# Ones-products moved, logits taken in twos, and pieces of g placed one per step, in an attention and two-MoE kernel

## The chip, the cores and the metric

One core of one Trainium2 chip runs the whole program. Its engines are TensorE (PE, and PEld for its weight loads), VectorE (DVE), ScalarE (ACT), GpSimd (POOL) and SyncE (SP), which only issues transfers here. The metric is the device time of one execution in microseconds (us), lower is better; several executions are timed and the median is quoted.

## What is computed

```
attention, per batch (2) and head (8), seq 768, head size 64:
  bucket(x) = the 6 sign bits of x @ proj
  scores = q k^T / 8 where bucket(q) == bucket(k), else -1e9
  x = softmax(scores) @ v                          -> 1536 tokens x 512
first MoE, 8 experts x 4 slots = 32 slots:
  logits = x @ phi
  d = softmax of logits over the tokens;  slot_input = d^T x
  slot_out = relu(slot_input @ w1[e]) @ w2[e]      (1024 hidden)
  x = softmax of logits over the slots @ slot_out
second layer:
  h = x @ w_in (512 x 2048);  g = h * sigmoid(1.702 h);  out = g @ w_out
```

## The kernel before

The program runs in four phases.

**Attention.** Sixteen heads of six tiles of 128 rows. For a tile p, `scores` (L591) makes 128x768 scores in PSUM, VectorE takes their minimum (L1023) and two small scales of it, ScalarE exponentiates (L891), TensorE turns the result in two banks (`transpose_probs`, L603), ScalarE and VectorE copy the turned halves out (L885, L1016), and `times_v` (L613) multiplies by v. Scores run two tiles ahead: TensorE makes the scores of tile p+2 as soon as the exponential of tile p is there, so for the first head it makes tiles 0 and 1 (`scores(0, 0, 0)`, `scores(0, 0, 1)`) and then has nothing to do until ScalarE has finished the exponential of tile 0. That is the first pause. Before the scores of head 1 (at tile 4 of head 0) TensorE also waits for that head's hashed bits, which SP copies into `stack_a2` and `stack_b2` with four DMAs (`place_bits`, L430).

**Products of ones.** `warm(bank, count)` (L573) multiplies a 128x128 square of ones by itself `count` times into a PSUM bank that nothing reads then. The profile has two matmul records for each product. Such calls stand in several places where TensorE would otherwise wait.

**Logits.** x has 12 tiles of tokens. `x_transposes(tile)` (L655) turns a tile in four squares, ScalarE takes the even tiles and VectorE the odd ones out of PSUM (`take_xt`, L369), `logits(pe, u)` (L353) makes the logits of tiles 2u and 2u+1, ScalarE copies them (`take_logits`, L361), and `sum_logits(u)` (L704) adds their parts into bank 7. Before the change the second batch goes round in single turns: two tiles turned, one `logits`, one `sum_logits`. When all six sums are in, VectorE takes maxima over the tokens, ScalarE exponentiates (L952), and TensorE forms the slot sums (L744). Between them stand products of ones, eight in the last place before the wait for `d_exped`. The weight fills that follow are issued by SP when half of the slot sums, and all of them, are done.

**Last phase.** `g_stack` holds the combined expert outputs times w_in, in 16 pieces of 32x512: four column blocks j, and for each block four row groups. `place_g` (L410) copies one piece after another; block j is needed by `up(4j)` (L849), which makes h for four steps j. There are 48 steps s, three groups of 16. TensorE runs `up` three steps ahead, then does 12 matmuls of step s (L870 to L872). ScalarE takes the sigmoid (L1000) and rounds the next block of w_out (`round_w`, L990); VectorE multiplies (L1198), rounds and splits g (L1186, L1188) and splits w_out (`split_w`, L1174). Before the change ScalarE places three pieces of block s+1 in each of the steps 0, 1 and 2, and VectorE the fourth. `up(4)` is issued by TensorE at its step 1, `up(8)` at step 5, `up(12)` at step 9.

The order of each engine's work is written out by hand; engines meet only at semaphores.

Of the kernel before, what the change touches and what calls it, by code (L numbers as in the profile page):

```python
# [36 lines left out]
def kernel_program(nc, qk, v, consts, phi, w1, w2, w_in, w_out, out):  # L37
# [8 lines left out]
    TILES = S // P  # L46
# [5 lines left out]
    NT = B * TILES  # L52
# [5 lines left out]
    NQ = P // QUAD  # L58
# [7 lines left out]
    with ExitStack() as ctx:  # L66
# [193 lines left out]
        g_placed = [sem(f"g_placed{y}") for y in range(2)]  # L260
# [82 lines left out]
        def logits(pe, u):  # L343

            b = 2 * u % 4
            for tile in (2 * u, 2 * u + 1):
                pe.wait_ge(xt_taken[tile % 4], tile // 4 + 1)
            if u >= 2:
                pe.wait_ge(lt_taken, u - 1)
            for y in range(2):  # L350
                for j in range(NQ):
                    c = 2 * (j % 2) + y
                    last = nc.tensor.matmul(ps[j * QUAD:(j + 1) * QUAD, 4 + u % 2, 0:P], phi_sb[:, c, :],  # L353
                                            x_t[:, b + j // 2, c, :], start=(y == 0), stop=(y == 1))
            last.then_inc(lt_ready, 1)

        def take_logits(act, u):
            act.wait_ge(lt_ready, u + 1)
            if u >= 2:
                act.wait_ge(la_ready, u - 1)  # L360
            nc.scalar.copy(l_part[:, u % 2, :], ps[:, 4 + u % 2, 0:P]).then_inc(lt_taken, 1)  # L361

        def take_xt(eng, copy, tile):

            b = tile % 4
            eng.wait_ge(xt_ready, tile + 1)
            if tile >= 4:
                eng.wait_ge(lt_ready, tile // 2 - 1)
            copy(x_t[:, b, :, :], ps[:, b, :].rearrange("p (c s) -> p c s", c=CH)).then_inc(xt_taken[b], 1)  # L369
# [37 lines left out]
        def place_g(copy, rows, j):  # L407

            for x in rows:
                last = copy(g_stack[x * QUAD:(x + 1) * QUAD, j * BANK:(j + 1) * BANK],  # L410
                            g_part[j * QUAD:(j + 1) * QUAD, x % 2, :])
            return last
# [156 lines left out]
        def _(pe):  # L569
            def warm(bank, count):  # L570

                for _ in range(count):
                    nc.tensor.matmul(ps[:, bank, 0:P], ones[:, :], ones[:, :], start=True, stop=True)  # L573
# [11 lines left out]
            def scores(m, r, p):  # L585

                rows = slice(p * P, (p + 1) * P)
                for a, b, used in ((stack_a1, stack_b1, P), (stack_a2, stack_b2, D + QUAD)):
                    for c in range(2):
                        cols = slice(c * HC, (c + 1) * HC)  # L590
                        last = nc.tensor.matmul(s_ps[p % 2][:, c, :], a[r][0:used, rows], b[r][0:used, cols],  # L591
                                                start=(a is stack_a1), stop=(a is stack_a2))
                last.then_inc(scores_ready, 1)
# [44 lines left out]
            pe.wait_ge(first_bits_dve, 1)  # L638
            scores(0, 0, 0)
            scores(0, 0, 1)  # L640

            def x_transposes(tile):
                e, t = divmod(tile, TILES)
                b = tile % 4
                if tile == 0:
                    pe.wait_ge(probs_ready, HEADS * TILES - 1)
                    pe.wait_ge(x_scaled, HEADS // B)
                elif tile == 2:
                    pe.wait_ge(probs_ready, HEADS * TILES)
                elif tile == TILES:  # L650
                    pe.wait_ge(x_scaled, HEADS)
                if tile >= 4:
                    pe.wait_ge(xt_taken[b], tile // 4)
                for c in range(CH):
                    last = nc.tensor.transpose(ps[:, b, c * P:(c + 1) * P], x_sb[:, CH * e + c, t, :], ident[:, :])  # L655
                last.then_inc(xt_ready, 1)
# [44 lines left out]
            def sum_logits(u):  # L701

                pe.wait_ge(lt_taken, u + 1)
                nc.tensor.matmul(ps[:, 7, 2 * u * SL:2 * (u + 1) * SL], l_part[:, u % 2, :], pair_sum,  # L704
                                 start=True, stop=True).then_inc(la_ready, 1)
# [10 lines left out]
            logits(pe, 1)  # L716
            for tile in range(4, TILES + 2):
                x_transposes(tile)
            logits(pe, 2)
            sum_logits(0)  # L720
            sum_logits(1)
            for u in range(TILES // 2 + 1, NT // 2):
                x_transposes(2 * u)
                x_transposes(2 * u + 1)
                logits(pe, u - 1)
                sum_logits(u - 2)
            logits(pe, NT // 2 - 1)
            for u in (NT // 2 - 2, NT // 2 - 1):
                sum_logits(u)

            warm(0, 3)
            pe.wait_ge(d_steps, 1)
# [2 lines left out]
            pe.wait_ge(d_steps, 2)  # L735
            nc.tensor.matmul(ps[:, 5, 0:SL], d_top.broadcast_to([SL, P]), stack_i[0:SL, :], start=True, stop=True)\
                .then_inc(d_spread, 1)
            warm(0, 8)
            pe.wait_ge(d_exped, 1)

            for tile in range(NT):
                e, t = divmod(tile, TILES)
                j = tile % NQ
                last = nc.tensor.matmul(ps[j * QUAD:(j + 1) * QUAD, 1, :], d_sb[:, tile, :],  # L744
                                        x_sb[:, CH * e:CH * (e + 1), t, :], start=(tile < NQ), stop=(tile >= NT - NQ))
# [5 lines left out]
            last = nc.tensor.matmul(ps[:, 6, 0:SL], ones[:, :], d_high, start=True, stop=True)  # L751
# [3 lines left out]
            for c in range(CH):  # L755
                last = nc.tensor.matmul(ps[:, 2, c * SL:(c + 1) * SL], slot_part[:, c * P:(c + 1) * P], stack_i[:, :],
                                        start=True, stop=True)
# [63 lines left out]
            for c in range(CH):  # L821
                last = nc.tensor.matmul(ps[:, 6, c * SL:(c + 1) * SL], acc_sb[:, c * P:(c + 1) * P], stack_i[:, :],
                                        start=True, stop=True)
# [18 lines left out]
            def up(s):  # L842
                g, fi = divmod(s, FC)
                if s >= 4:
                    pe.wait_ge(gate_ready, s - 3)
                if s % NQ == 0 and s < FC:
                    for y in range(2):
                        pe.wait_ge(g_placed[y], s // NQ + 1)
                nc.tensor.matmul(ps[:, fi % 4, :], g_stack[:, fi * P:(fi + 1) * P], c_t[:, g * BANK:(g + 1) * BANK],  # L849
                                 start=True, stop=True).then_inc(h_ready, 1)  # L850

# [5 lines left out]
            for g in range(G):  # L857
                for fi in range(FC):
                    s = g * FC + fi
# [6 lines left out]
                    for tt in range(4):  # L866
                        if g and fi == 0:
# [4 lines left out]
                        last = nc.tensor.matmul(ps[:, 4 + tt, :], g_low[:, s % DEEP, rows], w_h, start=False,  # L872
                                                stop=(fi == FC - 1))
# [8 lines left out]
        def _(act):  # L882
# [61 lines left out]
            take_xt(act, nc.scalar.copy, 4)  # L944
            take_xt(act, nc.scalar.copy, TILES)
            take_logits(act, 2)
            for u in range(TILES // 2 + 1, NT // 2):
                take_xt(act, nc.scalar.copy, 2 * u)
                take_logits(act, u - 1)
            take_logits(act, NT // 2 - 1)  # L950
            act.wait_ge(d_steps, 3)
            nc.scalar.activation(d_sb, d_sb, ACT.Exp).then_inc(d_exped, 1)  # L952
            act.wait_ge(c_steps, 2)
# [40 lines left out]
            for g in range(G):  # L994
                for fi in range(FC):
                    s = g * FC + fi
                    act.wait_ge(h_ready, s + 1)
                    if s >= 4:
                        act.wait_ge(gate_ready, s - 3)
                    nc.scalar.activation(sig[:, s % 4, :], ps[:, fi % 4, :], ACT.Sigmoid, scale=1.702)\  # L1000
                        .then_inc(sig_ready, 1)
                    if s + 1 < NQ:
                        act.wait_ge(g_steps, 2)
                        place_g(nc.scalar.copy, (0, 2, 1), s + 1).then_inc(g_placed[0], 1)
                    if s + 1 < FC:
                        round_w(s + 1)
                    if g and fi == 0:
                        take_y(act, nc.scalar.copy, g - 1, 0)
                if g == G - 1:
                    take_y(act, nc.scalar.copy, g, 0)  # L1010

        @block.vector
        def _(dve):
# [178 lines left out]
            for g in range(G):  # L1192
                for fi in range(FC):
                    s = g * FC + fi
                    dve.wait_ge(sig_ready, s + 1)
                    if s >= 2:
                        dve.wait_ge(g_split, s - 1)
                    nc.vector.tensor_tensor(gated[:, s % 2, :], ps[:, fi % 4, :], sig[:, s % 4, :], ALU.mult)\  # L1198
                        .then_inc(gate_ready, 1)
                    split_gated(s)  # L1200
                    if s + 1 < NQ:
                        place_g(nc.vector.tensor_copy, (3,), s + 1).then_inc(g_placed[1], 1)
                    if s + 1 < FC:
                        split_w(s + 1)
                    if g and fi == 0:
                        take_y(dve, nc.vector.tensor_copy, g - 1, 1)
                if g == G - 1:
                    take_y(dve, nc.vector.tensor_copy, g, 1)
# [53 lines left out]
```

## Time and profile before

| | us |
|---|---|
| median of 3 executions | 443.62 |
| the three | 442.78, 443.62, 445.02 |
| the profiled execution, whole | 444.75 |
| its span, first to last instruction | 443.0 |
| VectorE busy | 277.2 (63%) |
| ScalarE busy | 235.2 (53%) |
| GpSimd busy | 132.0 (30%) |

The span is 1.75 us shorter than the execution it was taken from. Busy times are of the one profiled execution. A matmul record's end is modelled and includes the time it takes to drain, so consecutive records overlap; the distance between the starts of two groups is the better measure of what the first one takes. The granted clock is that of TensorE, as a share of full speed: 1.00 is 2.4 GHz and 0.50 is 1.2 GHz.

### The profile page before, as it was taken

How to read it: one execution, taken by the hardware profiler on the slowest of the kernel's cores; microseconds unless marked ns; L12 is line 12 of the kernel's file. 1: busy time of each engine (PE TensorE's matmuls, PEld its weight loads, DVE VectorE, ACT ScalarE, POOL GpSimd, SP SyncE). 2: the span in 40 equal slices, each digit the busy share in tenths (PEclk: the TensorE clock that was granted, in tenths of full speed). 3: DMA queues.
4: the chain of work that ended last, by engine and by line, in shares of the span. 5: the costliest groups of instructions: out<-in, count | busy, mean ns of one | idle time of the engine just before them, and what ended most of it. 6: DMA issues, size and time to landing. Idle time of an engine off the chain costs nothing.

```text
span 443.0 us, 8323 instructions
## 1 busy us (share of the span) xinstructions
PE 433.9 (98%) x3017; PEld 323.5 (73%) x3017; DVE 277.2 (63%) x610; ACT 235.2 (53%) x471; POOL 132.0 (30%) x102
## 2 busy tenths in 40 slices
PE   7899999999999999999999999999999999999996
PEld 6777777677776777767676754467888888888885
DVE  4676766767667776677753511069995765657561
ACT  5777877878778787777863311158331322122211
POOL 2667655676556765567000000000000000000000
PEclk9699999999999999999999999999999999999999
DMA  4554653445545455357519399990000200020002
GB/s 172 181 205 133 189 197 112 177 131 188 197 115 173 132 188 195 121 171 227 207 39 339 137 376 400 410 380 21 0 2 0 96 0 1 1 95 2 0 1 95
DMA packets 27529, 64.31 MB, mean 145 GB/s; under 512 B 2928, under 2 KB 7024, under 8 KB 26992
## 3 DMA queue, kind: packets, MB, share of 16 engines
q1 hardware_dynamic: 27216, 63.38, 41.0%
q10 hardware_dynamic: 288, 0.59, 0.4%
q8 instruction: 16, 0.26, 0.2%
q14 instruction: 9, 0.07, 0.0%
HBM read 57.87 MB, written 3.15 MB: 138 GB/s over the span
## 4 chain that ended last, share of the span: by engine, by line
PE 94%; DVE 3%; ACT 1%; DMA 1%; issue 1%; SPq 0%; ACTq 0%
PE ps L591 17%; PE ps L613 15%; PE ps L603 14%; PE ps L870 10%; PE ps L872 10%; PE ps L871 10%; PE ps L769 3%; PE ps L790 3%; PE ps L849 2%; PE ps L581 2%; PE ps L573 2%; PE ps L622 1%; DVE low_raw L1023 1%; DMA arena<-in_qk 1%; PE ps L655 1%; ACT arena L891 1%
## 5 line engine op out<-in xcount | busy, mean ns | idle before, releaser
L1023 DVE TENSOR_REDUCE low_raw<-ps 128x1 f32<-128x768 f32 x96 | 91.6, 954 | 60.8 <-PE ps L591 60.4
L891 ACT ACTIVATE arena<-ps,exp_bias,exp_scale 128x768 f32<-128x768 f32 x96 | 95.2, 992 | 13.1 <-DVE exp_scale L1026 9.7
L591 PE MATMUL ps<-stack_b,stack_a 96*128 96x384 f32 (+1 forms) x384 | 94.2, 368 | 2.7 <-ACT arena L891 2.4
L591 PEld LDWEIGHTS ps<-stack_b,stack_a 96*128 96x128 f32 (+1 forms) x384 | 64.0, 194 | 26.6 <-ACT arena L891 24.4
L885 ACT COPY arena<-ps 128x384 f32<-128x384 f32 x144 | 63.8, 477 | 36.1 <-PE ps L603 36.1
L603 PE MATMUL ps<-const,arena 128*128 128x128 f32 x576 | 80.2, 276 | 0.3 <-ACT arena L885 0.3
L870 PE MATMUL ps<-w_high,g_high 128*128 128x512 f32 x192 | 75.1, 391 | 0.6 <-DVE g_low L1188 0.6
L872 PE MATMUL ps<-w_high,g_low 128*128 128x512 f32 x192 | 74.8, 390 | 0.0
L871 PE MATMUL ps<-w_low,g_high 128*128 128x512 f32 x192 | 74.8, 390 | 0.0
L603 PEld LDWEIGHTS ps<-const,arena 128*128 128x128 f32 x576 | 69.9, 142 | 4.5 <-ACT arena L891 0.5
L1000 ACT ACTIVATE arena<-ps 128x512 f32<-128x512 f32 x48 | 28.3, 600 | 76.9 <-PE ps L849 76.9
L613 PE MATMUL ps<-arena 128*64 128x384 f32 x384 | 68.8, 494 | 0.0
L613 PEld LDWEIGHTS ps<-arena 128*64 128x64 f32 x384 | 24.8, 136 | 28.4 <-issue 28.4
L1198 DVE TENSOR_TENSOR arena<-ps,arena 128x512 f32<-128x512 f32 x48 | 33.0, 688 | 19.8 <-ACT arena L1000 19.8
L870 PEld LDWEIGHTS ps<-w_high,g_high 128*128 128x128 f32 x192 | 36.1, 188 | 9.1 <-issue 1.7
L872 PEld LDWEIGHTS ps<-w_high,g_low 128*128 128x128 f32 x192 | 36.1, 188 | 7.5
L871 PEld LDWEIGHTS ps<-w_low,g_high 128*128 128x128 f32 x192 | 36.1, 188 | 7.3
L550 POOL TENSOR_TENSOR stack_a<-arena,const 128x768 fp32r<-128x768 f32 x14 | 20.5, 1467 | 68.0 <-PE ps L591 59.2
L1188 DVE TENSOR_TENSOR g_low<-arena,g_high 128x512 fp32r<-128x512 f32 x48 | 33.2, 693 | 1.7
L518 POOL TENSOR_TENSOR stack_b<-arena,stack_b 64x768 fp32r<-64x768 f32 x15 | 27.3, 1818 | 1.2
L507 POOL TENSOR_TENSOR stack_a<-arena,stack_a 64x768 fp32r<-64x768 f32 x15 | 27.4, 1829 | 0.1
L1016 DVE COPY arena<-ps 128x384 f32<-128x384 f32 x48 | 26.3, 548 | 0.1
(116 smaller groups left out, 408.5 us busy)
## 6 DMA issues: line engine op xcount, KB each, us to landing
ring_lo<-in_moe_w SPq DMA_DIRECT2D x6, 2048.0 KB, 12.3
ring_lo<-in_moe_w SPq DMA_DIRECT2D x12, 1024.0 KB, 5.4
arena<-in_qk SPq DMA_DIRECT2D x31, 384.0 KB, 3.4
arena<-in_moe_w SPq DMA_DIRECT2D x3, 2048.0 KB, 8.7
out<-ring_lo SPq DMA_DIRECT2D x12, 256.0 KB, 2.1
arena<-in_v SPq DMA_DIRECT2D x15, 192.0 KB, 2.4
x_sb<-in_moe_w SPq DMA_DIRECT2D x2, 1024.0 KB, 6.3
ring_lo<-in_moe_w_in SPq DMA_DIRECT2D x1, 2048.0 KB, 21.9
```

What stands on the lines that cost most here:

```text
L591: last = nc.tensor.matmul(s_ps[p % 2][:, c, :], a[r][0:used, rows], b[r][0:used, cols], start=(a is stack_a1), stop=(a is stack_a2))
L603: last = nc.tensor.transpose(ring[b][:, j * P:(j + 1) * P], probs[:, p % 2, kt * P:(kt + 1) * P], ident[:, :])
L613: last = nc.tensor.matmul(o_ps[x * D:(x + 1) * D, :], nat_v[:, r, kt, :], probs_t[:, at:at + HALF, kt, :], start=(kt == 0), stop=(kt == TI ...
L870: nc.tensor.matmul(ps[:, 4 + tt, :], g_high[:, s % DEEP, rows], w_h, start=(fi == 0), stop=False)
L871: nc.tensor.matmul(ps[:, 4 + tt, :], g_high[:, s % DEEP, rows], w_l, start=False, stop=False)
L872: last = nc.tensor.matmul(ps[:, 4 + tt, :], g_low[:, s % DEEP, rows], w_h, start=False, stop=(fi == FC - 1))
L885: nc.scalar.copy(probs_t[:, place(r, p), b * HALF:(b + 1) * HALF, :], ring[b].rearrange("p (a s) -> p a s", a=HALF)).then_inc(t_taken[b], 1)
L891: nc.scalar.activation(probs[:, p % 2, :].rearrange("p (c s) -> p c s", c=2), s_ps[p % 2], ACT.Exp, bias=exp_bias[:, r, p:p + 1], scale=ex ...
L1000: nc.scalar.activation(sig[:, s % 4, :], ps[:, fi % 4, :], ACT.Sigmoid, scale=1.702)\
L1023: nc.vector.tensor_reduce(low, s_ps[p % 2], axis=AX.XY, op=ALU.min).then_inc(min_found, 1)
L1188: nc.vector.tensor_tensor(g_low[:, s % DEEP, :], gated[:, s % 2, :], g_high[:, s % DEEP, :], ALU.subtract)\
L1198: nc.vector.tensor_tensor(gated[:, s % 2, :], ps[:, fi % 4, :], sig[:, s % 4, :], ALU.mult)\
```

## The change

There are four edits. Six products of ones are added after the first two score tiles of head 0. In the logits of the second batch, all four remaining tiles are turned together and logits and sums are done in pairs, on TensorE and, to match, on ScalarE. The eight products of ones ahead of the wait for `d_exped` become five. In the last phase ScalarE places all four pieces of block 1 in step 1, then one piece per step in steps 2 to 9 for blocks 2 and 3; VectorE places none after block 0, and `up` waits for VectorE's pieces in step 0 alone.

```
--- before.py
+++ after.py
@@ -638,6 +638,7 @@
             pe.wait_ge(first_bits_dve, 1)
             scores(0, 0, 0)
             scores(0, 0, 1)
+            warm(4, 6)
 
             def x_transposes(tile):
                 e, t = divmod(tile, TILES)
@@ -716,17 +717,18 @@
             logits(pe, 1)
             for tile in range(4, TILES + 2):
                 x_transposes(tile)
-            logits(pe, 2)
             sum_logits(0)
             sum_logits(1)
-            for u in range(TILES // 2 + 1, NT // 2):
-                x_transposes(2 * u)
-                x_transposes(2 * u + 1)
-                logits(pe, u - 1)
-                sum_logits(u - 2)
-            logits(pe, NT // 2 - 1)
-            for u in (NT // 2 - 2, NT // 2 - 1):
-                sum_logits(u)
+            logits(pe, 2)
+            logits(pe, 3)
+            for tile in range(TILES + 2, NT):
+                x_transposes(tile)
+            sum_logits(2)
+            sum_logits(3)
+            logits(pe, 4)
+            logits(pe, 5)
+            sum_logits(4)
+            sum_logits(5)
 
             warm(0, 3)
             pe.wait_ge(d_steps, 1)
@@ -735,7 +737,7 @@
             pe.wait_ge(d_steps, 2)
             nc.tensor.matmul(ps[:, 5, 0:SL], d_top.broadcast_to([SL, P]), stack_i[0:SL, :], start=True, stop=True)\
                 .then_inc(d_spread, 1)
-            warm(0, 8)
+            warm(0, 5)
             pe.wait_ge(d_exped, 1)
 
             for tile in range(NT):
@@ -844,8 +846,9 @@
                 if s >= 4:
                     pe.wait_ge(gate_ready, s - 3)
                 if s % NQ == 0 and s < FC:
-                    for y in range(2):
-                        pe.wait_ge(g_placed[y], s // NQ + 1)
+                    pe.wait_ge(g_placed[0], s // NQ + 1)
+                    if s == 0:
+                        pe.wait_ge(g_placed[1], 1)
                 nc.tensor.matmul(ps[:, fi % 4, :], g_stack[:, fi * P:(fi + 1) * P], c_t[:, g * BANK:(g + 1) * BANK],
                                  start=True, stop=True).then_inc(h_ready, 1)
 
@@ -944,10 +947,11 @@
             take_xt(act, nc.scalar.copy, 4)
             take_xt(act, nc.scalar.copy, TILES)
             take_logits(act, 2)
-            for u in range(TILES // 2 + 1, NT // 2):
-                take_xt(act, nc.scalar.copy, 2 * u)
-                take_logits(act, u - 1)
-            take_logits(act, NT // 2 - 1)
+            take_logits(act, 3)
+            take_xt(act, nc.scalar.copy, TILES + 2)
+            take_xt(act, nc.scalar.copy, TILES + 4)
+            take_logits(act, 4)
+            take_logits(act, 5)
             act.wait_ge(d_steps, 3)
             nc.scalar.activation(d_sb, d_sb, ACT.Exp).then_inc(d_exped, 1)
             act.wait_ge(c_steps, 2)
@@ -999,9 +1003,13 @@
                         act.wait_ge(gate_ready, s - 3)
                     nc.scalar.activation(sig[:, s % 4, :], ps[:, fi % 4, :], ACT.Sigmoid, scale=1.702)\
                         .then_inc(sig_ready, 1)
-                    if s + 1 < NQ:
+                    if s == 1:
                         act.wait_ge(g_steps, 2)
-                        place_g(nc.scalar.copy, (0, 2, 1), s + 1).then_inc(g_placed[0], 1)
+                        place_g(nc.scalar.copy, (0, 2, 1, 3), 1).then_inc(g_placed[0], 1)
+                    elif 2 <= s < 2 + 2 * NQ:
+                        last = place_g(nc.scalar.copy, ((s - 2) % NQ,), (s - 2) // NQ + 2)
+                        if s % NQ == 1:
+                            last.then_inc(g_placed[0], 1)
                     if s + 1 < FC:
                         round_w(s + 1)
                     if g and fi == 0:
@@ -1198,8 +1206,6 @@
                     nc.vector.tensor_tensor(gated[:, s % 2, :], ps[:, fi % 4, :], sig[:, s % 4, :], ALU.mult)\
                         .then_inc(gate_ready, 1)
                     split_gated(s)
-                    if s + 1 < NQ:
-                        place_g(nc.vector.tensor_copy, (3,), s + 1).then_inc(g_placed[1], 1)
                     if s + 1 < FC:
                         split_w(s + 1)
                     if g and fi == 0:
```

## Rows read from the trace of the kernel before

**Rows 1.** Busy time on the page: share of span, instructions.

```profile
...
PE 433.9 (98%) x3017; PEld 323.5 (73%) x3017; DVE 277.2 (63%) x610; ACT 235.2 (53%) x471; POOL 132.0 (30%) x102
```

**Rows 2.** Stretches: length, busy (count) PE, PEld, DVE, ACT, POOL, granted clock, DMA share, GB/s.

```profile
...
11.70:11.80 0.10, 0.00 (x0) 0.00 (x0) 0.10 (x1) 0.10 (x1) 0.10 (x1) 0.50 0.49 154
...
18.50:18.60 0.10, 0.10 (x2) 0.10 (x2) 0.00 (x0) 0.10 (x1) 0.00 (x0) 0.89 0.62 154
```

**Rows 3.** The same view, the stretch from the third tile's scores to 18.49.

```profile
...
12.31:18.49 6.18, 6.18 (x23) 5.99 (x24) 3.55 (x9) 3.78 (x8) 4.16 (x3) 0.50 0.34 109
```

**Rows 4.** Timeline, first 22 us: start, length, engine, line, operation, count, [idle before].

```profile
...
1.00 4.55 PE L573 MATMUL ps<-ones 128*128 128x128 f32 x22 [1.00 <-POOL ones L499]
...
8.90 1.64 PE L591 MATMUL ps<-stack_b,stack_a 128*128 128x384 f32 x8 [0.38 <-DVE stack_b L1062]
...
12.31 1.65 PE L591 MATMUL ps<-stack_b,stack_a 128*128 128x384 f32 x4 [1.77 <-ACT arena L891]
...
14.63 0.48 ACT L885 COPY arena<-ps 128x384 f32<-128x384 f32 x1 [1.20 <-PE ps L603]
```

**Rows 5.** Chain that ended last, first 30 us: start, length, what.

```profile
...
18.92 0.97 DVE low_raw L1023
...
20.28 1.09 ACT arena L891 x2
...
21.51 0.94 PE ps L591 x4
...
26.62 2.09 PE ps L613 x12
```

**Rows 6.** Timeline of SP's queue, the last copy of bits for head 1.

```profile
...
17.27 0.59 SPq L430 DMA_DIRECT2D stack_b<-bits  x1
```

**Rows 7.** Tile stack_a, 10 to 24 us: its DMAs from issue to landing.

```profile
...
DMA to landing us min/median/max: 2.0/2.3/2.6
```

**Rows 8.** Timeline, the turn from x to the logits of the second batch.

```profile
...
240.25 0.64 PE L353 MATMUL ps<-arena,small 128*32 128x128 f32 x16
...
240.83 0.66 PE L704 MATMUL ps<-const,arena 128*128 128x64 f32 x4
...
241.32 1.04 PE L655 MATMUL ps<-const,x_sb 128*128 128x128 f32 x8
...
242.29 0.65 PE L353 MATMUL ps<-arena,small 128*32 128x128 f32 x16
...
244.69 0.44 PE L704 MATMUL ps<-const,arena 128*128 128x64 f32 x2
...
245.05 0.65 PE L353 MATMUL ps<-arena,small 128*32 128x128 f32 x16
```

**Rows 9.** Chain that ended last, 246 to 257 us.

```profile
...
248.23 1.98 PE ps L573 x16
```

**Rows 10.** Timeline, the exponential that the slot sums need.

```profile
...
249.09 0.52 ACT L952 ACTIVATE arena<-arena 128x384 f32<-128x384 f32 x1 [3.06 <-DVE arena L1110]
```

**Rows 11.** Timeline, first steps of the last phase, ACT and DVE.

```profile
...
296.34 1.88 ACT L410 CAST g_stack<-arena 32x512 fp32r<-32x512 f32 x3
...
298.24 0.62 ACT L990 CAST w_high<-arena 128x512 fp32r<-128x512 f32 x1
298.26 0.42 DVE L410 CAST g_stack<-arena 32x512 fp32r<-32x512 f32 x1
...
298.77 0.59 ACT L1000 ACTIVATE arena<-ps 128x512 f32<-128x512 f32 x1
...
300.68 0.69 DVE L1188 TENSOR_TENSOR g_low<-arena,g_high 128x512 fp32r<-128x512 f32 x1
```

**Rows 12.** Timeline of PE alone: up(4), up(7) and up(8).

```profile
...
301.19 0.39 PE L849 MATMUL ps<-c_t,g_stack 128*128 128x512 f32 x1
...
310.44 0.39 PE L849 MATMUL ps<-c_t,g_stack 128*128 128x512 f32 x1
...
313.38 0.39 PE L849 MATMUL ps<-c_t,g_stack 128*128 128x512 f32 x1
```


## The prediction

> **What bounds the kernel now.** I read the page's busy times first: TensorE is busy for 98% of the span [rows 1], so a microsecond is worth something only where TensorE waits, runs at half clock, or does work that nobody needs. The second view is the granted clock by stretches: it is 0.50 at 11.7 us and comes back at 18.5 [rows 2]; the view shows no other low stretch. The third view is the timeline of those places. TensorE makes the first two score tiles from 8.90 to 10.54, then idles 1.77 us until ScalarE has the first exponential, and starts the third tile at 12.31 with the clock already at half [rows 4]. From there to 18.49 it is busy all the time, 6.18 us, at 0.50 [rows 3]. The fourth view is the chain that ended last: through the second half of the first head, around the slot sums (products of ones are on it there [rows 9]), and through the last phase, where it stays on TensorE. Between these places the chain is TensorE work that the diff doesn't touch.
>
> **Products in the first pause.** Six products are 12 records. At full clock 16 records took 1.98 us on the chain [rows 9], 0.124 each, so 12 take at most 1.49 and end at 12.03, before the 12.31 at which the exponential releases TensorE. They cost nothing while that cover holds; the cover is 0.28 us. At half clock 22 records took 4.55 us [rows 4], 0.207 each (the durations tell that the clock was low there); then 12 take 2.48 and hold the third score tile back by 0.7 us. Of the pause 0.3 to 0.5 us stays empty. TensorE had pauses of that size just before (0.38 ahead of 8.90 [rows 4]) at a clock of 1.00, so I take it that the clock stays up.
>
> What that gives back is not half of the low stretch, because at full clock the first head hangs on another loop. From the start of one tile's scores to those two tiles later, at full clock: 0.94 us for the scores (21.51), 1.36 from the start of the minimum to that of the exponential (18.92 to 20.28), 1.23 from there to the next scores (20.28 to 21.51) [rows 5]. That is 3.53 for two tiles. Third tile at 12.31, fifth at 15.84, first tile of head 1 at 19.37, if ScalarE is free each time. It isn't quite: two copies of a turned half at 0.48 [rows 4] sit in its queue between exponentials, and I add 0.2: 19.6. A second limit is the same place's wait for the hashed bits: the last of their DMAs is issued at 17.27 [rows 6], by POOL and SP, which no clock of TensorE slows, and lands 2.0 to 2.6 later [rows 7], at 19.3 to 19.9. I take 19.7 against 21.51 [rows 5]: 1.8 us earlier. The long `times_v` at 26.62 [rows 5] then lets the other engines catch up, and TensorE stays the bound. The two ends: 0 if the clock falls anyway, and 3.1 (half of the 6.18 [rows 3]) if nothing but TensorE limited the stretch.
>
> Beside this stands a rule of the Trainium skill, TensorE: Matmul & The Clock Gate, section Terms: the penalty is about the throttled time times one less the clock's share. For this stretch that rule makes 3.4 us, and the sum below would be 439.3 by it; it is a rule for work that TensorE alone bounds.
>
> How this stands to the median is the main uncertainty. The profiled execution took 444.75, the median is 443.62 and the three lie 2.24 apart. The clock's fall comes 1.2 us after TensorE stopped and its rise at 18.5 in the middle of unbroken work [rows 2, 4]: neither is tied to an instruction. So other executions may have a shorter low stretch. If all of the 1.13 that the profiled one lies above the median is this, the median holds only 0.7 of the 1.8; if none, all of it. I take 1.35 against the median.
>
> **Logits in pairs.** The work is the same, only the changes between kinds are in another order. Before, from the first `logits` of this stretch (240.25) to the last (245.05): 4.80 us. Its pieces: a `logits` to a sum 0.58 (240.25 to 240.83), two sums to the transposes 0.49 (to 241.32), two tiles turned 0.97 (to 242.29), one sum to `logits` 0.36 (244.69 to 245.05) [rows 8]. After: two pairs of sums ahead of `logits`, 0.49 to 0.58 each (0.36 and one more sum at 0.22), three `logits` at 0.58, four tiles in 1.94. That is 4.66 to 4.84. The copies of the last tiles by ScalarE and VectorE must be there before the last `logits`; with turns as before they are in time by about 0.2 us, so no wait is new. I count 0.05 gained, between 0.3 lost (a late copy) and 0.2 gained. No DMA moves: SP's fills here wait for other semaphores.
>
> **Five instead of eight products.** The 16 records hold TensorE from 248.23 to 250.21 [rows 9], but the exponential is done at 249.61 [rows 10]. Three products are 6 records, at 0.107 to 0.124 a gain of up to 0.74; the wait then ends last, at about 249.73. Gain 0.48, bounds 0.3 and 0.55. Late next is the exponential itself; the pause left is about 0.2 us. The slot sums end that much earlier, and with them the fills that SP issues behind them, so the stream of weights keeps its distance. The semaphore chain behind it on VectorE has to be ready 0.48 earlier too; its products for the other softmax leave little, and a loss of 0.1 there is in the bound.
>
> **Pieces of g.** In steps 0 to 2 ScalarE does a sigmoid (0.59), three pieces (1.88) and a rounding (0.62), 3.09 us a step, and VectorE one piece (0.42) [rows 11]. TensorE's own step is 2.94 (310.44 to 313.38) [rows 12]. From `up(4)` to `up(7)`, three steps, 9.25 us went by instead of 8.82 [rows 12]: 0.43 us lost, because the split of g waited for ScalarE's row of work. After the change step 0 has no piece for ScalarE but the rounding, from 296.34 to 296.96; then the sigmoid of step 1 to 297.55, then four pieces at 0.63, to 300.06. `up(4)` needs them at 301.19 [rows 12]: 1.1 us to spare. VectorE's split for step 1, which began at 300.68 [rows 11], loses the 0.42 piece ahead of it and begins near 300.15. After that ScalarE has 0.59, 0.63 and 0.62 in a step, 1.84 against 2.94. Gain 0.41, bounds 0.1 and 0.43. Queued behind the added pieces on ScalarE are the rounding of block 2 and the sigmoid of step 2; VectorE's split of block 2 waits for them, at about 300.7, when it has just finished step 1.
>
> **The sum.** Against the profiled execution: 444.75 - 1.8 - 0.05 - 0.48 - 0.41 = 442.0. Against the median: 443.62 - 1.35 - 0.05 - 0.48 - 0.41 = 441.33, I say 441.3. About 0.5% (2.2 us, a time of 441.4) is what a measurement of this kernel can tell from no change; the forecast lies on that edge.
>
> **The rivals.** (1) The clock falls all the same, because the pause that is left and those ahead of it are enough. For it: the clock fell after a pause of 1.77 us, and 0.38 and 0.5 are still there. Against it: the clock stands at 1.00 through many waits of 0.2 to 0.4 elsewhere. Time: 443.62 - 0.94 = 442.7. (2) The whole of the half comes back: the minimum and the exponential would have to be hidden. Against it speaks the loop of 3.53 us for two tiles. Time: 443.62 - 3.1 - 0.94 = 439.6. Chance small. (3) Slower: ScalarE's four pieces in step 1. The mechanism is one wait, that of `up(4)`. It decides once the last piece comes later than 301.2, which is 1.1 us more than I worked out, for instance if the sigmoid of step 1 or the pieces are held up. TensorE has already paused around 298 and would stop again with all 12 matmuls of step 1 behind the wait; a stop of 1 us and a low clock after it, at the 3.1 that a low stretch can cost, turn the 0.41 gained into 4.1 lost: 443.62 - 1.35 - 0.53 + 4.1 = 445.8. (4) The products don't do what they are for because the clock is at half when they run: then 0.7 is lost on top of (1), 443.4; it belongs to the same side as no change.
>
> **How the numbers follow.** The clock held, with a part or all of its price in the median: 0.76, from 442.0 (0.7 of it) to 440.9 (all), centre 441.3, a little over half of this under 441.4. Rival 1: 0.11. Rival 2: 0.07. Rival 4: 0.03. Rival 3: 0.03. Faster by over 0.5%: about 0.43 of the first and 0.07 of rival 2, 0.50. Within 0.5%: the other 0.33 of the first, rivals 1 and 4, 0.47. Slower: 0.03. The range takes in rival 1 and the ends of the unknown terms, and leaves out the deepest part of rival 2, rival 3 and rival 4: 439.9 to 442.9.
>
> **What would show each step.** Right: granted clock 1.00 between 11 and 19 us; the third score tile still at 12.3 with the 12 records ending before it; first scores of head 1 near 19.7, `times_v` near 24.8. The stretch from `logits` to `logits` within 0.15 us of 4.80. The slot sums starting within 0.1 us of the end of the exponential. `up(4)` to `up(7)` in 8.84 us. Wrong: a low clock anywhere, the third tile later than 12.4, a wait of TensorE for ScalarE at `up(4)`, or a before whose executions seldom show the low stretch at all; then the first edit's gain is missing from the times though it is in the trace.

## The result, and the profile after

| | before | after |
|---|---|---|
| median of 8 executions, us | 443.67 | 441.39 |
| lowest and highest, us | 442.78, 445.04 | 441.10, 441.67 |
| profiled execution, whole, us | 444.75 | 441.51 |
| its span, us | 443.0 | 439.7 |

The medians lie 2.28 us apart, a quotient of 0.9949. The ratio on record, which is not the quotient of the medians, is 0.9954 with a 95% interval of 0.9942 to 0.9965, or 1.6 to 2.6 us; the ratios below are of this kind too. The change is faster, on the edge of the 0.5% which I had called the least that can be told from no change, as the forecast of 441.3 was. The scatter shrank from 2.26 to 0.57 us, which turned out to say more about the cause than the median does.

The page of the changed kernel, to be read beside [rows 1]: its span, the busy times, and the granted clock in 40 slices, in which no slice is below 9 now:

```profile
span 439.7 us, 8335 instructions
...
PE 430.8 (98%) x3023; PEld 321.3 (73%) x3023; DVE 275.8 (63%) x607; ACT 237.4 (54%) x474; POOL 132.1 (30%) x102
...
PEclk9999999999999999999999999999999999999999
```

The same row of the page before, with its one low slice:

```profile
...
PEclk9699999999999999999999999999999999999999
```

The granted clock by stretches, in the columns of [rows 2]; the third column from the end is the clock:

```profile
...
11.00:12.00 1.00, 1.00 (x11) 1.00 (x9) 0.96 (x4) 0.56 (x2) 1.00 (x1) 1.00 0.42 61
12.00:13.00 1.00, 0.58 (x4) 0.39 (x3) 0.96 (x4) 0.91 (x3) 0.92 (x2) 1.00 0.97 332
...
16.00:17.00 1.00, 0.88 (x5) 0.84 (x6) 0.49 (x3) 1.00 (x4) 0.91 (x1) 1.00 0.25 62
```

It is 1.00 where it had been 0.50. The timeline of the same place, for [rows 4]:

```profile
...
9.20 1.66 PE L591 MATMUL ps<-stack_b,stack_a 128*128 128x384 f32 x8 [0.46 <-DVE stack_b L1070]
...
10.69 1.50 PE L573 MATMUL ps<-ones 128*128 128x128 f32 x12
...
12.62 0.97 PE L591 MATMUL ps<-stack_b,stack_a 128*128 128x384 f32 x4 [0.42 <-ACT arena L894]
...
14.99 0.99 ACT L894 ACTIVATE arena<-ps,exp_bias,exp_scale 128x768 f32<-128x768 f32 x1 [0.55 <-DVE exp_scale L1034]
...
19.71 0.94 PE L591 MATMUL ps<-stack_b,stack_a 128*128 128x384 f32 x4 [0.24 <-ACT arena L894]
```

The 12 records of the products lie between the first scores and the third tile's. They begin at 10.69 and end at 12.19, and the third tile starts at 12.62, released by ScalarE, 3.42 us after the first scores; before it was 12.31 - 8.90 = 3.41. So they cost nothing. The first scores themselves are 0.30 us later here (9.20 for 8.90), because the first loads landed later in this execution; that has to be taken out of every comparison of the two traces. The chain that ended last, for [rows 5]:

```profile
...
12.62 0.98 PE ps L591 x4
...
13.62 0.97 DVE low_raw L1031
...
14.99 1.09 ACT arena L894 x2
...
16.12 0.98 PE ps L591 x4
...
19.71 0.94 PE ps L591 x4
...
24.82 2.09 PE ps L613 x12
```

Between the scores the chain runs through VectorE's minimum (13.62) and ScalarE's exponential (14.99), so TensorE alone doesn't bound it. From the third tile to the first tile of head 1 it takes 19.71 - 12.62 = 7.09 us, where before it took 9.20. The first `times_v` is at 24.82 for 26.62: 1.80 earlier, 2.10 with the late start taken out. From there to the last phase of attention the distance between the two traces does not change: the turn of tile 4 begins 1.81 us earlier (236.52 for 238.33).

The chain around the logits and the slot sums, for [rows 8] and [rows 9] (L656 turns, L705 sums, L353 makes logits, L746 is the slot sums):

```profile
...
236.59 1.90 PE ps L656 x16
238.49 0.39 PE ps L705 x4
238.88 1.08 PE ps L353 x32
239.96 1.90 PE ps L656 x16
241.86 0.39 PE ps L705 x4
242.26 1.08 PE ps L353 x32
...
246.72 0.53 ACT arena L956
...
247.29 2.78 PE ps L746 x24
```

From the turn of tile 4 to the products behind the last sum TensorE takes 243.99 - 236.52 = 7.47 us, by the starts in the timeline; before it took 8.02. The slot sums begin at 247.29, 0.04 after ScalarE's exponential (246.72 + 0.53) ends. By the starts in the timeline they are 2.85 us earlier than before, and the products behind the last sum are 2.36 earlier.

The last phase, for [rows 11]: first ScalarE and VectorE (the records of VectorE are those of 297.08), then `up(4)`, `up(7)` and `up(8)` of TensorE, for [rows 12]:

```profile
...
293.37 0.61 ACT L994 CAST w_high<-arena 128x512 fp32r<-128x512 f32 x1
...
293.87 0.60 ACT L1004 ACTIVATE arena<-ps 128x512 f32<-128x512 f32 x1
...
294.50 2.51 ACT L410 CAST g_stack<-arena 32x512 fp32r<-32x512 f32 x4
...
297.03 0.62 ACT L994 CAST w_high<-arena 128x512 fp32r<-128x512 f32 x1
297.08 0.69 DVE L1196 TENSOR_TENSOR g_low<-arena,g_high 128x512 fp32r<-128x512 f32 x1
```

```profile
...
298.35 0.39 PE L852 MATMUL ps<-c_t,g_stack 128*128 128x512 f32 x1
...
307.19 0.39 PE L852 MATMUL ps<-c_t,g_stack 128*128 128x512 f32 x1
...
310.13 0.39 PE L852 MATMUL ps<-c_t,g_stack 128*128 128x512 f32 x1
```

ScalarE has the rounding, the sigmoid of step 1 and the four pieces done at 294.50 + 2.51 = 297.01, and `up(4)` comes at 298.35. From there to `up(7)` it is 8.84 us (9.25 before), three steps at TensorE's own 2.95.

Added up over the two traces, in us from place to place:

| stretch | gained |
|---|---|
| start to first scores | -0.30 |
| first scores to the first `times_v` (clock) | 2.10 |
| turn of tile 4 to the last sum (pairs) | 0.55 |
| products to the slot sums (five for eight) | 0.49 |
| `up(4)` to `up(8)` (pieces) | 0.41 |
| span | 3.3 |

The traces differ by 3.3 us and the medians by 2.28. Why they differ by 1.0 was the first question for the experiments.

### The profile page after: what moved, and what is told of

It reads as the page before. It is cut to its first block, busy times and chain, and to the rows that moved or that the text cites. A ratio compares the mean times of both kernels' runs of the same rounds, so it can differ in the third digit from the quotient of the medians.

```text
span 439.7 us, 8335 instructions
## 1 busy us (share of the span) xinstructions
PE 430.8 (98%) x3023; PEld 321.3 (73%) x3023; DVE 275.8 (63%) x607; ACT 237.4 (54%) x474; POOL 132.1 (30%) x102
## 4 chain that ended last, share of the span: by engine, by line
PE 93%; DVE 3%; ACT 2%; DMA 1%; issue 1%; SPq 0%; ACTq 0%; DVEq 0%
PE ps L591 17%; PE ps L613 15%; PE ps L603 13%; PE ps L873 10%; PE ps L875 10%; PE ps L874 10%; PE ps L771 3%; PE ps L792 3%; PE ps L852 2%; PE ps L581 2%; DMA arena<-in_qk 1%; DVE low_raw L1031 1%; ACT arena L894 1%; PE ps L573 1%; PE ps L622 1%; PE ps L656 1%
## 5 line engine op out<-in xcount | busy, mean ns | idle before, releaser
L591 PE MATMUL ps<-stack_b,stack_a 96*128 96x384 f32 (+1 forms) x384 | 92.4, 362 | 1.7 <-ACT arena L894 1.2
L591 PEld LDWEIGHTS ps<-stack_b,stack_a 96*128 96x128 f32 (+1 forms) x384 | 62.4, 189 | 25.9 <-ACT arena L894 23.7
L603 PE MATMUL ps<-const,arena 128*128 128x128 f32 x576 | 78.9, 272 | 0.4 <-ACT arena L888 0.3
L603 PEld LDWEIGHTS ps<-const,arena 128*128 128x128 f32 x576 | 68.7, 140 | 4.5 <-ACT arena L894 0.5
```

The lines of the kernel that those rows point to most:

```text
L603: last = nc.tensor.transpose(ring[b][:, j * P:(j + 1) * P], probs[:, p % 2, kt * P:(kt + 1) * P], ident[:, :])
```

## Experiments

**The kernel before, unchanged, and the clock of each execution.** The edit is none.

> The kernel before, unchanged, for the granted clock and span of each execution. Theory A (the low stretch differs from one execution to the next): mean clocks of the executions differ, some near 0.991, some nearer 0.995 or 1.00, and the time rises as the clock falls, by up to 2 us from the highest clock to the lowest. Theory B (the low stretch is always the one of the trace, and the times scatter for another reason): all executions show 0.991 within 0.001, whatever their time.

The executions of the kernel before in this comparison, all of one chip, fall into two groups. Where the mean clock is 1.00 (13 of 35) the median is 442.57; where it is 0.995 or 0.996 (22 of 35) it is 443.53, 0.96 more. The 11 of the copy agree: 442.57 (4) and 443.53 (7). Over all comparisons of this study there are 92 executions of the kernel before: 35 at 0.999 or 1.00, 54 at 0.994 to 0.996, and 3 at 0.991, which took 444.72 to 444.83. The trace that I had read had 0.991, the rarest case of these. (The 8 executions of the result have no clocks on record; two of them took 445.02 and 445.04, and by their times would be of this kind, so it may be less rare than 3 in 92.) Theory A holds in the main. Not all of the scatter is the clock: two executions at 0.999 and 1.00 took 443.41 and 443.54.

The profile of the copy is of the middle kind. Its clock by stretches (third column from the end):

```profile
...
12.00:13.00 1.00, 0.46 (x3) 0.46 (x4) 0.96 (x4) 0.91 (x3) 0.92 (x2) 1.00 0.78 255
13.00:14.00 1.00, 1.00 (x7) 0.96 (x7) 0.52 (x2) 0.67 (x2) 1.00 (x1) 0.76 0.93 372
14.00:15.00 1.00, 1.00 (x6) 1.00 (x5) 0.96 (x4) 0.56 (x2) 0.92 (x2) 0.50 0.25 90
...
16.00:17.00 1.00, 1.00 (x7) 1.00 (x6) 0.96 (x2) 0.36 (x1) 0.97 (x1) 0.54 0.21 52
```

The clock falls later, at about 13.5 us (0.76 is the mean of that slice), and is back shortly before 17: a low stretch of some 3.4 us, half as long as the one in [rows 2]. Its TensorE timeline begins so:

```profile
...
1.00 5.06 PE L573 MATMUL ps<-ones 128*128 128x128 f32 x22 [1.00 <-POOL ones L499]
...
12.54 0.97 PE L591 MATMUL ps<-stack_b,stack_a 128*128 128x384 f32 x4 [1.77 <-ACT arena L891]
```

The pause of 1.77 us ahead of the third tile is the same as in [rows 4], and the third tile's scores take 0.97 in it, at full clock, where they took 1.65. So the same pause costs nothing, 0.96 or about 2.1 us, depending on where the rise and fall of the clock lie in the execution.

**The products alone.**

```
             scores(0, 0, 1)
+            warm(4, 6)
```

> The six products in the first pause alone. The trace of the whole change shows 2.1 us from this edit, of which the times should show less if theory A holds: 443.67 less 0.9 to 1.3, about 442.5, ratio 0.997, all clocks 1.00 and the times within 0.6 us of each other. By theory B it is the full 2.1: 441.6, ratio 0.995.

442.64 median beside 443.31 of the same comparison, ratio 0.9987 (0.9978 to 0.9995); all 11 executions have a clock of 0.999 or 1.00 and lie within 0.46 us. That is the time of the kernel before where its clock stays up (442.57). So the products do one thing: they make every execution one of the good kind, and do not make the good kind better. The gain in the median is 0.67 here, less than I expected, because 13 of 35 executions had nothing to give.

**All but the products.**

```
             scores(0, 0, 1)
-            warm(4, 6)
```

> The whole change without the six products. The three other edits took 0.55, 0.48 and 0.41 us out of the trace, 1.44 in all: 443.67 - 1.44 = 442.2, ratio 0.9967, with the low stretch between 11 and 19 us back and the scatter of the kernel before (some 2 us). Rival: the other edits would have kept the clock up anyway; then the clock is 1.00 and the time that of the changed kernel, 441.4.

441.95, ratio 0.9972 (0.9962 to 0.9982), 1.36 us under the kernel before, with a clock of 0.996 or 0.995 in 6 of 11 executions, at 442.25, the others at 441.41. The rival falls: the other edits do nothing for the clock. The profiled execution happens to be one of the good kind, without any product in the pause:

```profile
...
1.00 4.13 PE L573 MATMUL ps<-ones 128*128 128x128 f32 x22 [1.00 <-POOL ones L499]
...
12.49 0.97 PE L591 MATMUL ps<-stack_b,stack_a 128*128 128x384 f32 x4 [1.76 <-ACT arena L893]
```

```profile
...
13.00:14.00 1.00, 1.00 (x10) 0.96 (x9) 0.52 (x2) 0.79 (x3) 0.99 (x1) 1.00 0.83 316
```

**Logits in pairs alone.** The edit is the diff's second part, on TensorE and ScalarE.

```
             for tile in range(4, TILES + 2):
                 x_transposes(tile)
-            logits(pe, 2)
             sum_logits(0)
             sum_logits(1)
+            logits(pe, 2)
+            logits(pe, 3)
...
```

> Logits in pairs alone. My prediction had 0.05 us for it; the trace of the whole change shows 0.55. If the 0.55 belongs to this edit, the stretch from the turn of tile 4 to the last sum takes 7.64 instead of 8.19 us in the trace, and the time is 443.1, ratio 0.9988. If it came with the other edits (the clock, or what stood in the queues), the stretch takes 8.1 and the time is 443.6.

The stretch takes 244.50 - 237.04 = 7.46 us between the same starts as above, for 8.02 before (the 8.19 and 7.64 of the expectation count to the end of the last sum). In executions of like clock: 442.93 for 443.53, and 441.87 for 442.57, 0.6 and 0.7 less. The 0.55 belongs to this edit. The overall ratio, 0.9991 (0.9980 to 1.0002), shows how a scatter of two kinds of execution hides it: 9 of the 12 were at 0.995 or 0.996. The edit changes the order on TensorE and on ScalarE together; no run separates the two.

**Sums ahead of logits, in single turns.**

```
                 x_transposes(2 * u)
                 x_transposes(2 * u + 1)
-                logits(pe, u - 1)
                 sum_logits(u - 2)
+                logits(pe, u - 1)
```

and the same swap ahead of the loop.

> The kernel before, with single turns kept, but in each turn the sum before the logits, so that turned tiles are followed by a sum and no longer by logits. Theory 1: what my prediction missed is mostly the step from transposes straight to logits, 0.11 us each time (1.92 against 1.81 for 16 records of transposes in the two traces), three times: the stretch from the turn of tile 4 to the last sum goes from 8.19 to about 7.85 us. Theory 2: the gain comes from fewer changes between kinds of work, of which this edit takes hardly any away: the stretch stays at 8.1 to 8.2. Times: 0.3 lower in like executions by theory 1, the same by theory 2.

The stretch takes 244.81 - 236.97 = 7.84 us by the starts, 0.18 under the 8.02 of before, where theory 1 asked for 0.34 less and theory 2 for nothing. In executions of like clock 443.33 for 443.59, and 442.57 for 442.71. The timeline (L704 sums, L353 logits, L655 turns; L369 is VectorE's copy of tile 11):

```profile
...
238.77 0.56 PE L704 MATMUL ps<-const,arena 128*128 128x64 f32 x4
...
239.26 0.64 PE L353 MATMUL ps<-arena,small 128*32 128x128 f32 x16
...
239.83 1.09 PE L655 MATMUL ps<-const,x_sb 128*128 128x128 f32 x8
...
240.76 0.33 PE L704 MATMUL ps<-const,arena 128*128 128x64 f32 x2
...
242.73 0.69 DVE L369 COPY arena<-ps 128x512 f32<-128x512 f32 x1 [1.07 <-PE ps L655]
...
242.79 1.38 PE L353 MATMUL ps<-arena,small 128*32 128x128 f32 x32
...
244.10 0.88 PE L704 MATMUL ps<-const,arena 128*128 128x64 f32 x4
```

After 16 records of transposes the sum starts 1.80 us after them (238.77 - 236.97), where `logits` had started 1.92 after: 0.12, as in theory 1. But for 8 records it is 0.93 for 0.97, only 0.04 each. And the last two `logits` take 1.31 us here for 1.08 in the changed kernel: the second needs tile 11, whose copy ends at 242.73 + 0.69 = 243.42. Here a late copy shows up that I had allowed for. In the changed kernel the sums of the pair before stand ahead of both `logits`: the copy of tile 11 ends at 241.90 + 0.69 = 242.59, and the second `logits` starts at about 242.69, so it is hidden by 0.1 us. By its pieces this run gains 0.20 in the turns and 0.10 in the sums and loses 0.13 in the `logits`, where the late copy costs 0.23. So the order alone can carry most of the 0.24 of the turns; how the rest of the 0.55 divides between order and fewer changes isn't shown. Neither theory carries it alone. For the changed kernel, by the pieces of the two traces ([rows 8] with their neighbours, against its own), the 0.55 is, by starts, 0.24 in the turns (1.92 + 0.97 + 0.97 against 2 x 1.81), 0.16 in four `logits` (4 x 0.58 against 2 x 1.08), and 0.15 in the sums between (0.49 + 0.27 + 0.36 against 0.48 + 0.49).

**Five products for eight, alone.**

```
-            warm(0, 8)
+            warm(0, 5)
             pe.wait_ge(d_exped, 1)
```

> Five instead of eight products ahead of the slot sums, alone. My prediction: 0.48 us, the slot sums then begin within 0.1 us of the end of the exponential; 0.48 less in each group of executions of like clock (443.05 where the clock is 0.996, 442.1 where it is 1.00). Rival: the other edits' shift made the room, and the products were hidden; then the same times as before, 443.53 and 442.57.

442.24 for 442.80 us at clock 1.00 and 443.15 for 443.60 at 0.996, 0.56 and 0.45 less; ratio 0.9984 (0.9975 to 0.9993). The timeline shows the products and the slot sums (L744):

```profile
...
246.21 1.38 PE L573 MATMUL ps<-ones 128*128 128x128 f32 x10
...
247.71 2.78 PE L744 MATMUL ps<-x_sb,arena 128*32 128x512 f32 x24
```

1.50 us from start to start, where it was 1.98. The 0.48 is there and it is paid in full.

**The pieces of g alone.** The edit is the diff's last three parts.

```
-                    if s + 1 < NQ:
+                    if s == 1:
...
+                    elif 2 <= s < 2 + 2 * NQ:
...
-                    if s + 1 < NQ:
-                        place_g(nc.vector.tensor_copy, (3,), s + 1).then_inc(g_placed[1], 1)
```

> The pieces of g alone. My prediction: 0.41 us, up(4) to up(7) in 8.84 instead of 9.25 us; 443.1 at clock 0.996 and 442.15 at 1.00. Rival: the stalls of steps 1 to 3 only move to a later step (up(8) or up(12) waits for the last pieces); then no change in the times, with a wait of TensorE at one of those.

442.38 for 442.80 at clock 1.00, and 443.26 for 443.60 at 0.996: 0.42 and 0.34 less; ratio 0.9985 (0.9975 to 0.9995). In its trace `up` comes at 301.49, 304.43, 307.38, 310.33, 313.27 and so on, every 2.95 us through `up(12)`. No later step waits.

**Three products in the pause.**

```
-            warm(4, 6)
+            warm(4, 3)
```

> The changed kernel with three products in the first pause instead of six; about 1.0 us of the pause stays empty. If any shorter pause helps in proportion: executions with clock 0.996 get rarer than the 6 of 11 without products, but there are some, near 442.25, beside the others at 441.4. If the pause only has to be under a bound and 1.0 is under it: none, all at 441.4 as with six. If 1.0 is over it: as without products, 6 in 10.

441.37, five executions, all at a clock of 0.999 or 1.00. The kernel before had 1.00 in 13 of the 29 executions beside it. The profiled one:

```profile
...
1.00 4.55 PE L573 MATMUL ps<-ones 128*128 128x128 f32 x22 [1.00 <-POOL ones L499]
...
10.58 0.83 PE L573 MATMUL ps<-ones 128*128 128x128 f32 x6
12.51 0.98 PE L591 MATMUL ps<-stack_b,stack_a 128*128 128x384 f32 x4 [1.10 <-ACT arena L894]
```

The products of the start take 4.55 us here, as in [rows 4]; their length tells where the clock's rise lay. With that same start the kernel before fell to half at 11.7, and this one, with a pause of 1.10 instead of 1.77, does not. Three products are enough in these five executions; so few can't exclude a rare low one.

**Twelve products in the pause.**

```
-            warm(4, 6)
+            warm(4, 12)
```

> The changed kernel with twelve products in the first pause. 24 records take 2.6 us at 0.107 each and up to 3.0 at 0.124, from 1.6 us after the first scores began; the pause to be filled ends 1.8 us later. If what they last over the pause goes straight into the path, as I reckoned for products at half clock, the third score tile starts 0.9 us later and the time is 0.9 higher than the changed kernel's: 442.3. Rival: the first head has slack (ScalarE already busy with the second exponential), and only 0.3 us or less of the 0.9 reaches the end: 441.7.

442.12, ratio to the kernel before 0.9973 (0.9964 to 0.9983), and 0.75 over the three products of the same comparison. The timeline:

```profile
...
8.97 1.66 PE L591 MATMUL ps<-stack_b,stack_a 128*128 128x384 f32 x8 [0.50 <-DVE stack_b L1070]
10.46 2.84 PE L573 MATMUL ps<-ones 128*128 128x128 f32 x24
13.06 0.95 PE L591 MATMUL ps<-stack_b,stack_a 128*128 128x384 f32 x4
```

The third tile starts 13.06 - 8.97 = 4.09 us after the first scores, 0.67 more than with six, because 24 records last 2.60; I had expected 0.9, and a time of 442.3. The first `times_v` is later by the same 0.67 (25.19 - 8.97 = 16.22, for 24.75 - 9.20 = 15.55). All of what the products last over the pause reaches the end; the rival with slack in the first head falls.

**The changed kernel again, beside the kernel before.** The edit is none.

> The changed kernel beside the kernel before on one chip, with the clock of every execution. If the four edits add up (0.96 from the clock in two of three executions, 0.55, 0.48 and 0.41): all clocks 1.00, the median 0.6 to 1.0 plus 1.44 under the one before, ratio 0.9945 to 0.9955. If they overlap: less than the sum by 0.3 or more.

441.40 for 443.51, ratio 0.9958 (0.9942 to 0.9975), just above the 0.9945 to 0.9955 that I expected; clocks 0.998 to 1.00. Two of the six executions took 441.96 and 442.13, both at clock 1.00, and the cause of that is open. The kernel before at clock 1.00 has 442.71, so the three edits that have nothing to do with the clock give 1.3 of the 1.45 in the traces (and 442.57 - 441.41 = 1.16 in the comparison without products, at like clock). The four add up, or nearly so: 0.1 to 0.3 us of the sum may be missing, which is about the scatter between chips.

## Why the prediction held, point by point

**The products' own cost.** Forecast: nothing, with 0.28 us of cover. Measured: nothing, the third tile 3.42 us after the first scores for 3.41. The 0.42 us of pause left does not bring the clock down in any of the 11 executions with the products alone, the 8 of the result or the 6 of the repeat. Rival 1 falls, and so does rival 4: the 12 records took 1.50 us, not the 2.5 of half clock.

**What the clock gives back in the trace.** Forecast 1.8, measured 2.10. The step that failed is the 0.2 that I added for ScalarE's copies between exponentials. Two tiles take 3.50 (12.62 to 16.12) and then 3.59 us (to 19.71), together 7.09, where my bare loop of 3.53 twice had 7.06 and I took 7.39. The landing of the bits, which I had as a second limit, isn't one: SP issued the last copy at 16.96,

```profile
...
16.96 0.59 SPq L430 DMA_DIRECT2D stack_b<-bits  x1
```

and it took 2.0 to land, so the bits were there at 18.96, 0.75 before the scores that need them. Rival 2, half of the low stretch, asked for 3.1; it falls, since at full clock the loop of minimum and exponential bounds the first head. The rule of the Trainium skill (TensorE: Matmul & The Clock Gate, section Terms) gives, as estimates, 3.4 for the low stretch of that trace and 1.7 for the shorter one; measured are 2.10 and 0.96. The page states no condition for its rule, and that it is for work which TensorE alone bounds was my reading. In this case, with the minimum and the exponential on the path, it came out too high both times.

**How the profiled execution stands to the median.** Here the reasoning was right and the size was off. I took it that the low stretch differs between executions and counted 1.35 of its cost against the median. It does differ, but the trace showed the rarest case (3 of 92), and the median one is of the middle kind, with a share of executions that lose nothing. What the result leaves for this edit is 2.28 - 1.45 = 0.83, and alone it gave 0.67. That is my own lower end of 0.7, for a median that lacks all of what the profiled execution lay above it; I went 0.5 to 0.7 above it.

**Logits in pairs.** Forecast 0.05, between 0.3 lost and 0.2 gained; measured 0.55, alone and in the whole. This is the term that was mis-sized, and outside its bounds. I had given each change between kinds one price from one place, so that the stretch ahead of the last `logits` came to 4.66 to 4.84. By the starts in the trace it took 4.36 (from 238.33, the first sums, to about 242.69), outside the 0.15 around 4.80 that was my sign. The pair of sums cost 0.48 and 0.49, as I had it at the low end. But the four tiles took 1.81 and not 1.94, and three `logits` 1.58 and not 1.74, because the second behind a first takes 0.50 and not 0.58. Another 0.11 came from the tiles turned ahead of this stretch (1.81 for 1.92), which I had not counted at all. The deviations all have the same sign. The late copy, which I feared here, appeared only with the other order.

**Five products, and the pieces of g.** Forecast 0.48 and 0.41, measured 0.49 and 0.41 in the trace, and alone in the times 0.45 to 0.56 and 0.34 to 0.42. Rival 3, a late piece at `up(4)`, had 1.1 us to spare by my count and 1.3 by the trace (297.01 against 298.35).

**The sum.** 0.5 too much for the clock and 0.5 too little for the pairs cancel. That the forecast of 441.3 met 441.39 so closely is luck; the parts are 0.83 + 0.55 + 0.49 + 0.41 = 2.28 where I had 1.35 + 0.05 + 0.48 + 0.41 = 2.29. The 0.83 is only what is left over, so that this sum has to come out. With the 0.67 that the products gave alone it is 2.12.

## What to carry to other kernels

Look at the clock and the time of every execution before pricing a low stretch from one trace: the same pause cost 0, 0.96 or 2.1 us, and the profiled execution can be the rarest. Filler work in a pause pays as insurance; three products did what six did, and what lasted beyond the pause went straight into the time here, so fill less than all of it. Where small kinds of TensorE work alternate, the order has a price: here pairs took the changes between kinds from ten to six and gave 0.55 us, and the swap to one change fewer gave 0.18 although a copy came late. Price each neighbour by itself, not every change by one figure.

## What I had not expected of the hardware

The length of the first 22 records of products, all before the first scores, was 4.07 to 5.07 us in the traces of this study. The granted clock reads 1.00 there throughout, while in [rows 4] these records take 0.207 us each on average (4.55 over 22, slow ones and fast ones together), where the twelve above take 0.125 and the 24 of the long pause 0.108 from start to start: the first rise isn't in the clock's rows and has to be read from durations. Seven traces have no products in the pause. In the two with the shortest start (4.07 and 4.13 us) the clock did not fall at the pause of 1.77; with 4.55 and 4.71 it fell for the long stretch (0.991), and with 4.83, 5.06 and 5.07 for the shorter one. Six products (starts of 4.07, 4.15 and 5.07), three (4.55) and twelve (5.06) kept it up. At 4.55 and at 5.07 there is one trace with products and one without, and only the one without falls. That is a pattern in twelve traces; why the start decides is not shown.
